# Gate logits in one piece ahead of a merge, and one rounded plane ahead of a ReLU, in a fused attention and two-layer expert kernel

## What was changed

The gate logits of the tile before, two batches behind `down` at f = 2 and two at f = 3, are all four issued behind `down` at f = 1, just ahead of that block's second slot. Of the next tile's three planes of x, ScalarE rounds plane 0 ahead of the ReLU of block 15 instead of behind it; planes 1 and 2 stay behind it.

```diff
-        def rows_hi(t):
+        def rows_hi(t, planes=range(KD)):
             act.wait_ge(x_in, 96 * t + 96)
             after(act, up_done, NF1 * t)
-            for k in range(KD):
+            for k in planes:
                 act.activation(x_h[:, k, :], x_raw[:, k, :], ACT.Copy).then_inc(x_hi, 1)
@@ ScalarE, for each block
             t = dt + 1
+            if f == NF1 - 1 and t < NCH:
+                rows_hi(t, range(1))
             block_relu(dt, f)
             if f == NF1 - 1 and t < NCH:
-                rows_hi(t)
+                rows_hi(t, range(1, KD))
             block_squares(dt, f)
@@ TensorE, for each block
                 down(dt, f - 1)
             elif dt >= 1:
                 down(dt - 1, NF1 - 1)
-            if dt >= 1 and f in (2, 3):
-                for b in range(2 * f - 4, 2 * f - 2):
+            if dt >= 1 and f == 1:
+                for b in range(B):
                     gate_logits(dt - 1, b)
```

## What the kernel has to compute

```python
# q, k, v: (4, 8, 768, 48); beta: (4, 8, 768)
for t in range(S):                                   # delta rule, token after token
    y[:, :, t] = einsum('bhd,bhde->bhe', q_t, state)
    v_old = einsum('bhde,bhd->bhe', state, k_t)      # k_t normalised
    state = state + beta_t * einsum('bhd,bhe->bhde', k_t, v_t - v_old)
x = y, as (3072 tokens, 384)
h = maximum(x @ w_in, 0)                             # 384 x 2048
x = (h * h) @ w_out                                  # 2048 x 384
logits = x @ w_gate                                  # 384 x 8
expert = argmax(logits);  gate = softmax(logits)[expert]
out[token] = gate * (maximum(x @ w1[expert], 0) @ w2[expert])   # 8 experts, 384 x 1024 x 384
```

## Baseline

| | |
|---|---|
| median of 3 runs | 932.74 us (928.26 to 933.80) |
| profiled execution's own time | 929.39 us |
| its span in the profile | 927.7 us |
| granted TensorE clock, mean of the span | 0.976 |
| TensorE busy (PE) | 879.3 us, 95% |
| VectorE busy (DVE) | 460.8 us, 50% |
| ScalarE busy (ACT) | 436.8 us, 47% |
| GpSimd busy (POOL) | 193.9 us, 21% |
| chain that ended last | PE 83%, DVE 8%, issue 3%, ACT 2%, DMA 2% |
| TensorE idle before L1271 (up), waiting for x_l | 0.5 us in all, once |
| TensorE idle before L1284 (down), waiting for h_l | 2.9 us in all |

### Profiler output for the unedited kernel

The page is one execution under the profiler, slowest core; times in us unless marked ns, Lnnn a source line. Parts: engine busy times, 40 slices in busy tenths (PEclk is TensorE's granted clock), DMA queues, the critical chain, the costliest instruction groups (busy, mean ns, idle before and its releaser), DMA issues.

```text
span 927.7 us, 28496 instructions
## 1 busy us (share of the span) xinstructions
PE 879.3 (95%) x11390; PEld 742.4 (80%) x11391; DVE 460.8 (50%) x948; ACT 436.8 (47%) x813; POOL 193.9 (21%) x146
## 2 busy tenths in 40 slices
PE   3669999999999999999999999989999999999998
PEld 3667777787878887888788878768899898898987
DVE  5999578845784577458632252342322332231221
ACT  3244764756385638653744565613333323333232
POOL 3000000000000000000000052537766360675211
PEclk9679999999999999999999999979999999999999
DMA  9008956954595478547753888237677452552100
GB/s 326 12 4 271 341 183 202 362 164 122 148 346 149 122 195 308 142 124 211 209 155 112 261 264 270 101 134 242 221 254 273 144 203 76 203 206 91 54 25 6
DMA packets 61673, 167.76 MB, mean 181 GB/s; under 512 B 8287, under 2 KB 18693, under 8 KB 58499
## 3 DMA queue, kind: packets, MB, share of 16 engines
q1 hardware_dynamic: 54914, 136.49, 45.4%
q0 software_dynamic: 6560, 29.70, 9.0%
q10 hardware_dynamic: 96, 0.10, 0.0%
HBM read 143.04 MB, written 23.40 MB: 179 GB/s over the span
## 4 chain that ended last, share of the span: by engine, by line
PE 83%; DVE 8%; issue 3%; ACT 2%; DMA 2%; POOL 1%; SPq 0%; ACTq 0%; DVEq 0%; POOLq 0%
PE HP L1271 7%; PE ACC L1284 7%; PE HP L1273 7%; PE HP L1272 7%; PE ACC L1286 6%; PE ACC L1285 6%; PE HP L1661 5%; PE HP L1662 5%; PE HP L1663 5%; PE ACC L1693 5%; PE ACC L1692 5%; PE ACC L1694 5%; PE P L1672 3%; PE P L1191 1%; PE P L1112 1%
## 5 line engine op out<-in xcount | busy, mean ns | idle before, releaser
L417 POOL TENSOR_TENSOR we_l<-raw_e,we_h 128x768 fp32r<-128x768 f32 x16 | 29.8, 1876 | 560.3 <-ACT we_h L558 560.3
L524 ACT ACTIVATE relu<-HP 128x512 f32<-128x512 f32 x96 | 57.4, 598 | 176.9 <-PE HP L1273 176.7
L836 DVE TENSOR_TENSOR h_l<-h,h_h 128x512 fp32r<-128x512 f32 x96 | 66.6, 693 | 136.2 <-ACT h_h L532 136.1
L1284 PE MATMUL ACC<-h_h,ring 128*128 128x512 f32 x288 | 117.5, 408 | 2.9 <-DVE h_l L836 2.9
L1271 PE MATMUL HP<-x_h,ring 128*128 128x512 f32 x288 | 117.9, 409 | 0.5 <-DVE x_l L829 0.5
L1286 PE MATMUL ACC<-h_l,ring 128*128 128x512 f32 x288 | 113.2, 393 | 0.8 <-issue 0.8
L1285 PE MATMUL ACC<-h_h,ring 128*128 128x512 f32 x288 | 113.1, 393 | 0.0
L1273 PE MATMUL HP<-x_l,ring 128*128 128x512 f32 x288 | 112.7, 391 | 0.0
L1272 PE MATMUL HP<-x_h,ring 128*128 128x512 f32 x288 | 112.5, 391 | 0.0
L1503 POOL TENSOR_TENSOR we_l<-raw_e,we_h 128x1536 fp32r<-128x1536 f32 (+2 forms) x24 | 83.9, 3518 | 19.3 <-DMA we_h<-in_w 18.9
L1605 DVE TENSOR_TENSOR hT_l<-P,hT_h 128x512 fp32r<-128x512 f32 x60 | 38.7, 686 | 92.6 <-ACT hT_h L1554 92.6
(11 more groups left out here) (227 smaller groups left out, 1691.9 us busy)
## 6 DMA issues: line engine op xcount, KB each, us to landing
ring<-w_scratch SPq DMA_DIRECT2D x160, 384.0 KB, 3.6
raw_e<-in_w SPq DMA_DIRECT2D x12, 1536.0 KB, 6.8
w_scratch<-ring SPq DMA_DIRECT2D x32, 384.0 KB, 4.5
we_h<-in_w POOLq DMA_DIRECT2D x6, 1536.0 KB, 9.4
kT<-in_kT SPq DMA_DIRECT2D x24, 256.0 KB, 4.9
kk<-in_k SPq DMA_DIRECT2D x24, 256.0 KB, 6.5
qT<-in_qT SPq DMA_DIRECT2D x24, 256.0 KB, 5.9
raw_e<-in_w SPq DMA_DIRECT2D x16, 384.0 KB, 5.7
```

The lines of the kernel that those rows point to most:

```text
L1284: pe.matmul(ACC[m][:, :], wout_h[:, cols], h_h[n % 2][:, :], start=f == 0, stop=False)
```

## Expected

TensorE, 95% busy with 83% of the chain of waits through it, was taken as the bound. 932.7 - 1.8 (gate logits) - 0.2 (plane) = 930.7 us, range 926.5 to 934.5 us.

## Timing with the edit

Slower: a run takes 1.8% more time than it did.

| | before | after |
|---|---|---|
| median | 930.5 us (4 runs, 925.9 to 933.8) | 947.17 us (4 runs, 943.31 to 952.95) |
| ratio | | 1.0185, 95% interval 1.0148 to 1.0223 |
| profiled execution, its span | 929.39 us, 927.7 us | 952.95 us, 951.2 us |
| granted TensorE clock, mean of the span | 0.976 | 0.964 |
| TensorE busy | 879.3 us, 95% | 886.5 us, 93% |

What follows compares the result with a forecast made beforehand.

Steps and rivals of the forecast that it cites:

- should cost nothing extra: Logits put together before the merge's small matmuls: no extra cost in four tiles, 0.20 us in the fifth, which has no merge behind.
- The saving beside it: Gate logits: fewer changes between small and large matmuls on TensorE, 4 x 0.40 + 0.20 = 1.8 us saved.
- The slow way named in the prediction: Second merge, four tiles: TensorE arrives before ScalarE's 3.1 us of copies, stands 0.7 us or more, ReLUs delayed: 936 us.
- The plane ahead of the ReLU: ScalarE's first plane starts about 0.5 us earlier, but VectorE takes it no earlier; counted as 0.2 us saved.
- 95% busy: TensorE over the span: it bounds the touched stretch, so only what it issues or waits for can move the end.

## Afterwards

### Why the prediction was wrong

**Forecast and main cause.** The forecast was 930.7 us with a range to 934.5 us, a small gain; the kernel took 947.17 us. The main cause is that TensorE ran out of instructions. The change puts the 96 small matmuls of the gate logits straight in front of a merge, a step of the delta rule made of 128 small matmuls more. With their weight loads these are 448 instructions in 2.3 us. TensorE's instructions arrive in pieces of 256, and from the first tile to the last no instruction of a new piece began less than 2.2 us after that piece's transfer began, in the traces of before and after. In the changed kernel TensorE stood still in the tiles' first blocks for 4.82, 4.68, 0.84, 0.36, 2.03 and 1.66 us, 14.4 us together, against 1.2 us before. That these stalls are supply is shown by three runs. With 128 instructions added once, far ahead, the stall moved from the merge's 118th matmul to its 54th and kept its number in the stream (957.4 us). With nine large matmuls between logits and merge, stalls of 4.8 and 4.7 us fell to 2.2 us (941.8 us). With the same uncut piece three blocks later, behind both merges, these stalls were gone and two of 1.14 and 0.38 us stood elsewhere (927.9 us, ratio 0.9993). With the gate logits moved and the plane left alone the loss was all there (950.7 us).

**The clock took a second share.** Around the stalls of four tiles, and behind a wait in the fifth, the clock stood at its lower level; large matmuls then started 0.43 us apart for 0.23 us, which cost about 1.7 us behind the first stall (eight distances took 3.54 us for 1.84 us). Of the 23.5 us between the two profiled executions, 13.2 us are the stalls and 1.9 us a longer wait for the gate's choice in the last tile (2.62 us for 0.71 us). For the slow stretches the trace has its own measure: in these tiles the clock was lower for 27.3 us, with TensorE busy for 22.0 us of them, and before at no time. At half the clock that costs up to 11 us, an estimate; the remaining 8.4 us are in keeping with it, less what the change saved and the few us by which executions of one kernel vary. That the stalls brought the clock down is likely and not shown: in a run with wider logit matmuls it fell without one.

**The step that failed.** It was the sentence that put together, and straight in front of the merge's small matmuls, the logits "should cost nothing extra". It took each small matmul's spacing (48 in 0.52 us) as a price that holds for a run of any length. It holds only for as long as the instructions are there. The saving beside it was right in kind: the last tile, where no merge follows, gained 0.3 us at its blocks f = 1 to 3, where 0.2 us was forecast. But 1.8 us of gain stood against 13.2 us of new stalls.

**The sign was in the trace of before.** Its three "issue" waits of TensorE in the tiles' first blocks stand within the second merge (0.20 us), between the first merge and the logits (0.81 us) and within the logits (0.15 us). When TensorE's instructions are numbered in order, all three fall on a number 193 beyond a multiple of 256, as every stall of the changed kernel there does. The new instructions' transfer had begun only 2.3 to 3.0 us before several of the pieces were needed. The prediction passed over them as small. They said that the supply had little reserve there.

**The slow way named in the prediction** (TensorE ahead of ScalarE's copies at the second merge, 936 us) did not come about: no wait of TensorE on those copies stands in the tiles of the changed trace. The second merge did stall in one tile (1.66 us), but at a piece's end.

**The plane ahead of the ReLU** was read rightly. With it alone the kernel took 929.5 us, ratio 1.0015 (0.9996 to 1.0035). ReLU and squares are where they were in sum, and VectorE, busy with its substitution until 258.5 us, did not take the plane that was ready at 258.03 us.

**"95% busy" misled.** TensorE being the bound was taken to mean that only its work and its named waits can move the end. Its own instruction supply is a third thing; here it showed as "issue", a wait for nothing that the profile records.

The Trainium skill has the shape of this in "Runtime: NRT & Kernel Launch", section "Instruction fetch mechanics": a first-in-first-out store, refilled in blocks of 16 KiB (256 instructions). The 16 KB transfers and the spacing of the stalls agree. The same section calls the cost of crossing a block "mostly hidden", because instructions are issued more slowly than they are brought; for runs of small matmuls this case's traces differ, with up to 4.8 us at a crossing, and the measurement decides.

### What to carry to other kernels

Count instructions, not only microseconds, where small matmuls are placed: a run of some hundred back to back (here 448 in 2.3 us) can empty the instruction supply of TensorE, and large matmuls between such runs are what hides the next transfer. So keep small pieces apart rather than gather them: 27 large matmuls behind the nearest merge the same piece cost nothing, straight in front of one it cost 17 us. A merge alone, 256 instructions, can overrun the supply too: with 128 instructions added ahead of the tiles TensorE stood 3.31 us behind one in the first tile, which carries no logits. If a trace has "issue" waits in front of small matmuls, even of 0.2 us, number TensorE's instructions in order and see whether they fall on one remainder of 256; if so, anything that adds or moves instructions ahead of them, however cheap, can move the time by several us.

### What the runs showed of the hardware that was not expected

- TensorE's instructions came 256 at a time, in transfers of 16 KB that took 0.88 to 2.3 us; from the first tile to the last the first instruction of a piece began 2.2 us or more after its transfer did. All "issue" stalls of 0.3 us or more within tiles 1 to 4, in all eight traces, stood at the same place of a piece of 256. When a transfer is started, and whether the heavy DMA traffic beside it (share 0.75 around the first stall) delays it, was not tried and stays open.
- The clock fell with no idle time in front of it: behind 24 small matmuls of 128 columns of weights and a merge, 4.0 us in which TensorE was busy throughout, the granted clock was 0.54 for the next 3.5 us. And with nine large matmuls between logits and merge, a stall of 2.16 us in one tile left the following matmuls at 0.23 us apart, while one of 2.19 us in another was followed by matmuls 0.43 us apart.
- In the last tile two of the small operations of VectorE that rank the experts took 1.4 to 1.8 us while GpSimd was at its subtractions, in the kernel before too; others beside them took 0.18 or 0.19 us. With the change a third one (the choice of the expert, 1.71 us for 0.19 us) was hit, and TensorE waited 2.62 us for 0.71 us; every kernel with the logits at f = 1 has this wait. That GpSimd causes it was seen side by side only, not tested.
